# A tile's x split and its first FFN product made inside the attention program

**Profile.** How to read it: one execution, slowest core, us unless ns; L and a number is a source line. 1 busy time by engine, 2 the same in 40 slices (tenths; PEclk the granted TensorE clock), 3 DMA queues, 4 the chain that set the end, 5 groups by cost and what they waited for, 6 DMA issues and landing times.

```text
span 801.1 us, 15309 instructions
## 1 busy us (share of the span) xinstructions
PE 729.2 (91%) x4211; PEld 615.0 (77%) x4212; DVE 468.4 (58%) x1149; ACT 388.7 (49%) x830; POOL 241.8 (30%) x248
## 2 busy tenths in 40 slices
PE   3899999999987999999999999879999899989971
PEld 2788888888875788888888877668888788878851
DVE  3878788788854676767676765743512372615124
ACT  3778787888860233423232333253522472626246
POOL 1756666575735212443313111000100100000002
PEclk9999999999999999999999999999999999999995
DMA  6463636455305230101000001774711184434310
GB/s 161 117 151 98 164 92 155 110 141 125 97 9 169 59 119 28 66 27 65 26 13 26 13 27 54 249 253 158 264 54 40 60 292 166 164 126 163 134 40 7
DMA packets 36711, 85.77 MB, mean 107 GB/s; under 512 B 5232, under 2 KB 9328, under 8 KB 36656
## 3 DMA queue, kind: packets, MB, share of 16 engines
q1 hardware_dynamic: 32112, 73.81, 31.4%
q0 software_dynamic: 3680, 9.75, 3.2%
q10 hardware_dynamic: 864, 1.59, 0.6%
HBM read 69.04 MB, written 18.44 MB: 109 GB/s over the span
## 4 chain that ended last, share of the span: by engine, by line
PE 60%; DVE 3%; ACT 3%; issue 2%; ACTq 0%; POOL 0%; DVEq 0%; POOLq 0%
PE ffn_h_ps L1521 13%; PE ffn_h_ps L1553 13%; PE ffn_y_ps L1432 13%; PE ffn_h_ps L1412 11%; PE ffn_ct_ps L1536 2%; PE ffn_g_ps L1447 2%; PE ffn_ct_ps L1421 2%; PE ffn_h_ps L1576 1%; PE ffn_h_ps L1590 1%; PE ffn_h_ps L1491 1%; PE ffn_g_ps L1441 1%; ACT moe_hid L1056 1%; ACT moe_ht_hi L1060 1%; ACT w_hi L1076 1%; DVE w_raw L1151 0%
## 5 line engine op out<-in xcount | busy, mean ns | idle before, releaser
L970 POOL DMA_INDIRECT out<-moe_y,moe_token x27 | 30.2, 1118 | 260.3 <-ACT moe_y L1066 259.8
L1228 DVE TENSOR_TENSOR moe_ht_lo<-ffn_ct_ps,moe_ht_hi 128x1024 fp32r<-128x1024 f32 x27 | 33.0, 1223 | 84.5 <-ACT moe_ht_hi L1060 84.5
L379 DVE TENSOR_REDUCE att_neg_max<-att_s_ps 128x1 f32<-128x512 f32 (+3 forms) x112 | 58.0, 542 | 36.1 <-PE att_s_ps L484 21.2
L298 ACT CAST att_pt_hi<-att_t_ps 128x512 fp32r<-128x512 f32 (+2 forms) x128 | 58.0, 479 | 42.4 <-PE att_t_ps L508 37.3
L386 DVE TENSOR_TENSOR att_pt_lo<-att_t_ps,att_pt_hi 128x512 fp32r<-128x512 f32 (+2 forms) x128 | 66.6, 541 | 1.8 <-ACT att_pt_hi L298 1.4
L1521 PE MATMUL ffn_h_ps<-w_hi,moe_x_hi 128*128 x152 | 62.2, 409 | 4.1 <-DVE w_lo L1238 2.1
L1238 DVE TENSOR_TENSOR w_lo<-w_raw,w_hi 128x1024 f32 x48 | 55.6, 1220 | 17.3 <-ACT w_hi L1076 16.2
L1553 PE MATMUL ffn_h_ps<-w_hi,moe_ht_hi 128*128 x152 | 61.6, 405 | 2.5 <-DVE moe_ht_lo L1228 2.3
L489 PE MATMUL att_s_ps<-att_k_hi,att_q_st 128*128 128x512 f32 (+3 forms) x128 | 50.5, 396 | 12.9 <-DVE att_k_lo L395 12.2
L934 POOL DMA_INDIRECT routed<-ffn_row,ffn_place_u x18 | 18.8, 1046 | 139.7 <-DVE ffn_place_u L1215 123.3
L1056 ACT ACTIVATE moe_hid<-ffn_h_ps 128x1024 f32<-128x1024 f32 x27 | 27.8, 1029 | 68.2 <-PE ffn_h_ps L1521 61.8
(11 more groups left out here) (260 smaller groups left out, 1980.7 us busy)
## 6 DMA issues: line engine op xcount, KB each, us to landing
w_raw<-in_w SPq DMA_DIRECT2D x64, 512.0 KB, 5.5
att_k_raw<-in_kT SPq DMA_DIRECT2D x32, 288.0 KB, 4.5
att_q_raw<-in_qT SPq DMA_DIRECT2D x32, 288.0 KB, 4.3
moe_x_row<-routed SPq DMA_DIRECT2D x25, 258.0 KB, 3.2
routed<-ffn_padding SPq DMA_DIRECT2D x20, 258.0 KB, 5.1
att_v_raw<-in_v SPq DMA_DIRECT2D x32, 160.0 KB, 3.1
att_w_raw<-in_w_in SPq DMA_DIRECT2D x8, 256.0 KB, 4.3
att_w_raw<-in_w_out SPq DMA_DIRECT2D x8, 256.0 KB, 4.2
```

What stands on the lines that cost most here:

```text
L298: done = nc.scalar.copy(dst(pt_hi), src)
L379: done = v.tensor_reduce(neg_max[:, b, c:c + 1], score[u][:, c0:c0 + min(P * (i + 1), SEQ)], AX_X, ALU.max, negate=True)
L1228: v.tensor_tensor(ht_lo[:, :], ht_ps[:, :], ht_hi[:, :].bitcast(F32), ALU.subtract).then_inc(ht_lo_ready, 1)
```

**Old kernel.**

| what | value |
|---|---|
| time, median of 3 runs | 805.24 us (804.44 to 806.88) |
| the profiled execution: its time, its span | 803.02 us, 801.1 us |
| PE busy | 729.2 us (91%) |
| DVE, ACT, POOL busy | 468.4, 388.7, 241.8 us |
| PE in 240.00 to 244.40 us | busy 1.05 us |
| PE in 244.40 to 251.80 us | busy 7.40 us, granted clock 0.77 |
| PE in 251.80 to 258.50 us | busy 5.38 us, granted clock 1.00 |
| PE in 267.60 to 280.00 us | busy 12.40 of 12.40 us, granted clock 1.00 |
| tile 0's centring ends, DVE | 258.47 us |
| POOL issues the DMA behind its constants | 249.96 us |

**Reference program.**

```python
def attn(q, k, v):                       # 4 x 8 heads, 576 x 64, mask in blocks of 64
    s = mask(q @ k.T / 8)
    p = exp(s - max(s)); return (p / (sum(p) + 1e-9)) @ v
def moe(x, w_in, w_out, g_ln):           # x: 2304 x 512
    h = x @ w_in                         # 2304 x 1024
    sm = exp(h - max(h)); sm = sm / (sum(sm) + 1e-9)
    solu = h * sm
    ln = (solu - mean(solu)) / sqrt(var(solu) + 1e-6) * g_ln
    return ln @ w_out                    # 2304 x 512
def moe2(x, w_gate, w_output_gate, w1, w2):   # each token to its best expert of 8
    e = argmax(x @ w_gate)
    return gate(x) * (relu(x @ w1[e]) @ w2[e])
out = moe2(moe(attn(q, k, v), w_in, w_out, g_ln), ...)
```

**Change tried.** The score tile s_ps and three semaphores now outlive attention's program: the FFN gets s_ps as its h_ps. In attention's last pair POOL splits x of tile 0 into two new tiles, between the first half of v and the last weights. PE makes the first product of tile 0 from them in two halves of 12 matmuls, one (columns 0 to 511 of h) after the first of the last v products, the other behind attention's last transposes. In the FFN's program tile 0's split and product are gone; tile 1's product starts with the matmuls that need only the high part of x; ACT copies tile 0's transposed high part before tile 1's exponential; and DVE copies tile 2's x ahead of tile 0's centring.

```diff
...
         ident = const["ident"]
         half_sel = sb("half_sel", [P, P], F32R)
         mask_diag = sb("mask_diag", [P, MASK_BLOCK], F32R)
+        sb("line", [P, 16], F32)
+        ahead_hi, ahead_lo = (sb(f"ahead_{n}", [P, DC, P], F32R) for n in ("hi", "lo"))
+        x_first = xT[:, :].rearrange("p (c t) -> p c t", c=DC)[:, :, 0:P]
         half_raw, mask_raw = prob["D"][:, 0:P], prob["D"][:, P:P + MASK_BLOCK]
 
-        s_ps = psum("s_ps", [P, 4 * 512])
         t_ps = psum("t_ps", [P, 2, 512])
         o_lo = psum("o_lo", [P, 512])
         o_hi = psum("o_hi", [P, 512])
...
         pv_hi = [sem("pv_hi_0"), sem("pv_hi_1")]
         lo_copied, hi_copied = sem("lo_copied"), sem("hi_copied")
         LAST = PAIRS - 1
+        TILE_0_DONE = PAIRS - BATCH + 1
+        x_hi_ready, x_lo_ready, h_ready = ffn["x_hi_ready"], ffn["x_lo_ready"], ffn["h_ready"]
 
         def is_first(p):
             return type(p) is int and p == 0
...
                 wait_alone(pool, inverted, p + 1, walked)
                 g.tensor_copy(inv_wide[:, :, :], row_inv[:, b, 0:8].unsqueeze(2).broadcast_to([P, 8, HD])).then_inc(widened, 1)
 
+            def split_first():
+
+                g.tensor_copy(ahead_hi[:, :, :], x_first).then_inc(x_hi_ready, 1)
+                pool.wait_ge(x_hi_ready, 1)
+                g.tensor_tensor(ahead_lo[:, :, :], x_first, ahead_hi[:, :, :].bitcast(F32), ALU.subtract).then_inc(x_lo_ready, 1)
+
             def pair(p, b, *weights):
                 if not is_first(p):
                     widen(p - 1, 1 - b)
...
                     low_q(p + 1, 1 - b)
                     pool.wait_ge(q_split, p + 2)
                 split_v(0, p)
+                if not has(p + 1):
+                    pool.wait_ge(out_scaled, TILE_0_DONE)
+                    split_first()
                 split_weights(p, b, *weights)
                 split_v(1, p)
 
...
                     pair(2 * i + b, b)
             pair(LAST - 1, 0)
             pair(LAST, 1)
+            def first_product(n, unit):
+
+                pe.wait_ge(x_lo_ready, 1)
+                pe.wait_ge(exped[unit], PAIRS)
+                for k in range(DC):
+                    for a, (xs, ws) in enumerate(((ahead_hi, win_hi), (ahead_hi, win_lo), (ahead_lo, win_hi))):
+                        done = t.matmul(s_ps[:, n * 512:(n + 1) * 512], xs[:, k, :], ws[:, 2 * k + n, :],
+                                        start=(k == 0 and a == 0), stop=(k == DC - 1 and a == 2))
+                return done
+
+            pe.wait_ge(w_lo, FC)
             values_lo(0, LAST)
+            first_product(0, "C")
             values_hi(1, LAST, 0)
             values_hi(1, LAST, 1)
             values_lo(1, LAST)
             spread_inverse(LAST, 1, (lo_ready["L1"], PAIRS))
+            first_product(1, "L1").then_inc(h_ready, 1)
 
 
 TILES = TOKENS // P
...
         FROZEN = TILES // 2 - 1
         ready, frozen, first_masked = sem("ready"), sem("frozen"), sem("first_masked")
         first_known, turns_known = sem("first_known"), sem("turns_known")
-        x_hi_ready, x_lo_ready = sem("x_hi_ready"), sem("x_lo_ready")
-        h_ready, h_max, h_exp = sem("h_ready"), sem("h_max"), sem("h_exp")
+        x_hi_ready, x_lo_ready, h_ready = ffn["x_hi_ready"], ffn["x_lo_ready"], ffn["h_ready"]
+        h_max, h_exp = sem("h_max"), sem("h_exp")
         soft = sem("soft")
         SOFT = 8
         rstd_ready = sem("rstd_ready")
...
                 g.tensor_tensor(x_lo[:, b], xT[:, :, bass.ds(i * P, P)], x_hi[:, b].bitcast(F32),
                                 ALU.subtract).then_inc(x_lo_ready, 1)
 
-            split_x(0, 0)
             split_x(1, 1)
             g.memset(before_b[:, :], 1.0).then_inc(consts, 1)
             g.memset(ones_b[:, :], 1.0).then_inc(consts, 1)
...
                     nc.scalar.copy(w1_hi[:, 0, c, :], w_raw[:, FIRST_W1 + c, :]).then_inc(high, 1)
 
             exponential(0, 0)
-            exponential(1, 1)
             act.wait_ge(consts, CONSTS)
             highs(0, 0)
+            exponential(1, 1)
             exponential(2, 0)
             highs(1, 1)
             finish_row(0, 0, first=True)
...
                 if left > 1:
                     w_lows(s + 1, W1_CHUNKS)
 
-            high_x(0, 0, first=True)
             high_x(1, 1, first=True)
             maximum(0, 0)
+            high_x(2, 0)
             centre(0, 0)
-            high_x(2, 0)
             maximum(1, 1)
             dve.wait_ge(consts, CONSTS)
             lows(0, 0)
...
                                             start=(k == 0 and a == 0), stop=(k == DC - 1 and a == 2))
                 done.then_inc(h_ready, 1)
 
+            def up_high_first(i, b):
+
+                pe.wait_ge(x_hi_ready, i + 1)
+                for n in (0, 1):
+                    for k in range(DC):
+                        for ws in (win_hi, win_lo):
+                            t.matmul(h_ps[:, b, n * 512:(n + 1) * 512], x_hi[:, b, k, :], ws[:, 2 * k + n, :],
+                                     start=(k == 0 and ws is win_hi), stop=False)
+                    if n == 0:
+                        pe.wait_ge(x_lo_ready, i + 1)
+                    for k in range(DC):
+                        done = t.matmul(h_ps[:, b, n * 512:(n + 1) * 512], x_lo[:, b, k, :], win_hi[:, 2 * k + n, :],
+                                        start=False, stop=(k == DC - 1))
+                done.then_inc(h_ready, 1)
+
             def turn(i, b, first=False):
                 pe.wait_ge(soft, SOFT * (i + 1))
                 if not first:
...
                     done = t.matmul(g_ps[:, 3 * E:4 * E], ones_b[:, :], seen_b[:, :], start=True, stop=True)
                 done.then_inc(ranks, 1)
 
-            up(0, 0)
-            up(1, 1)
+            up_high_first(1, 1)
             pe.wait_ge(consts, CONSTS)
             pe.wait_ge(loads, 16)
             turn(0, 0, first=True)
...
         exp_w["low"] = ctx.enter_context(nc.semaphore("w_low"))
         with ExitStack() as shared:
             slot_sb = slot_buffers(nc, shared)
+        ffn = {n: ctx.enter_context(nc.semaphore("ffn_" + n)) for n in ("x_hi_ready", "x_lo_ready", "h_ready")}
+        score_ps = ctx.enter_context(nc.psum_tensor("score_ps", [P, 2 * F], F32))
         with ExitStack() as first:
             def sb1(name, shape, dt):
                 return first.enter_context(nc.sbuf_tensor(name, shape, dt))
...
```

More of the change, by code:

```diff
@@ L48, in wait_alone, with attention @@
     eng.sem_inc(walked, 1)
-def attention(nc, qT, kT, v, w_in, w_out, g_ln, xT, win_hi, win_lo, wout_hi, wout_lo, const):
+def attention(nc, qT, kT, v, w_in, w_out, g_ln, xT, win_hi, win_lo, wout_hi, wout_lo, const, s_ps, ffn):
     with ExitStack() as ctx:
@@ L636, in solu_and_experts @@
 def solu_and_experts(nc, w_gate, w1, w2, w_raw, routed, out, xT, win_hi, win_lo, wout_hi, wout_lo, table, const, exp_w,
-                     slot_sb):
+                     slot_sb, h_ps, ffn):
     ident = const["ident"]
@@ L729, in solu_and_experts @@
         small = w_raw[0:1, 2, 0:6 * SLOTS].rearrange("p (a s) -> p a s", a=6)
-        h_ps = psum("h_ps", [P, 2, F])
         ct_ps = psum("ct_ps", [P, F])
@@ L1660, in program @@
                        for half in (0, 1) for n in ("w2_hi", "w2_lo")]
-            attention(nc, qT, kT, v, w_in, w_out, g_ln, xT, *weights, const)
+            attention(nc, qT, kT, v, w_in, w_out, g_ln, xT, *weights, const, score_ps, ffn)
             exp_w |= {n: right(n, [P, 2, FIRST_W1, CHUNK], F32R) for n in ("w1_hi", "w1_lo")}
@@ L1664, in program @@
             xT_tiles = xT[:, :].rearrange("p (c t) -> p c t", c=DC)
-            solu_and_experts(nc, w_gate, w1, w2, w_raw, routed, out, xT_tiles, *weights, table, const, exp_w, slot_sb)
+            solu_and_experts(nc, w_gate, w1, w2, w_raw, routed, out, xT_tiles, *weights, table, const, exp_w, slot_sb,
+                             score_ps[:, :].rearrange("p (a n) -> p a n", a=2), ffn)
 def kernel(q, k, v, moe_w_in, moe_w_out, moe_g_ln, moe2_w_gate, moe2_w_output_gate, moe2_w1, moe2_w2):
```

**Predicted.** PE alone was taken to bound the FFN stage from tile 1's transposes on, at 267.58 us before and 260.8 us after, 6.7 us earlier. The sum was 805.24 - 6.7 = 798.5 us, range 796.0 to 801.8 us.

**After the run.** Run time went down by 0.69%.

The changed kernel takes 799.39 us (median of 7 runs, 797.24 to 802.77) against 805.56 us before (7 runs, 801.16 to 806.88): a ratio of 0.9931, 95% interval 0.9904 to 0.9959, so 3.3 to 7.7 us faster.

The account below looks back on a forecast made before the run.

Parts of the forecast that it names:

- The saved time is worth its full size, as PE works back to back from tile 1's transposes on.: From 267.58 us PE works back to back through the FFN stage, so nothing later gives back the 6.7 us.
- Where the first 5.7 us come from.: Tile 0's product ends at 245.3 us and its maximum starts at about 246.1 us, 5.7 us early.
- Half of the product fits into PE's wait for DVE.: Half of tile 0's product, 2.7 us, starts where PE waits 1.19 us; the last v products slip about 1.5 us.
- The next program waits for PE.: After attention, the FFN's program waits for PE's second half; if it doesn't, the gain is about 8.3 us.
- POOL's split costs nothing.: In attention's last pair, POOL's split of 1.9 us fits into its idle 2.37 us before the last weights, delaying nothing.
- The product at full clock takes 1.9 us less.: Tile 0's 24 matmuls took 7.36 us at a fallen clock, against 5.45 us for the same 24 at 274.15 us.
- tile 1 is transposed at once, its centring being done by then: In the FFN, the third product ends at 260.8 us and PE transposes tile 1 without waiting, 6.7 us earlier.
- the power that POOL computes ahead of tile 2's split: POOL's power takes 1.0 us, between DMA 1.2 and split 1.3, giving x_lo of tile 2 at 255.3 us.

**Why the prediction was right, and the step that missed.**

The main cause of the 6.2 us: PE makes tile 0's first product without waiting at the program boundary, partly in time in which it stood idle, and at full clock. With that move alone, the FFN's order left as it was, 5.50 us of the 6.22 us in the trace were there, and the timed ratio was 0.9898 (0.9852 to 0.9943). The prediction was 798.5 us; 799.39 us were measured. All positions below are counted from DVE's last subtraction in attention, since that came 1.38 us later in the profiled execution after the change, with a fall of the clock at 20 to 30 us (0.83 against 1.00), in a stretch whose instructions the change leaves as they were.

- **The saved time is worth its full size, as PE works back to back from tile 1's transposes on.** Right. Tile 1's transposes came 6.22 us earlier, and nothing gave it back: in the two traces PE's lead was 4.84 us there and still 4.83 us at 519.48 us of the execution before, deep in the experts' stage. The reason given, that PE alone bounds what follows, holds for the FFN stage only; among the experts PE waits for DVE, but as long as before (2.43 us in both ahead of that matmul). The medians differ by 805.56 - 799.39 = 6.17 us; with an interval of 3.3 to 7.7 us, that this comes so close to 6.22 us is luck. The two profiled executions alone differ by 3.6 us, because the clock fell at different places in them: 0.83 at 640 to 650 us before, and 0.83 or 0.84 at 20 to 30, 710 to 720 and 760 to 780 us after.
- **Where the first 5.7 us come from.** Right. Before, the way from PE's idle time to tile 0's maximum was 1.19 us idle + 3.27 us of v products and transposes + 3.35 us idle + 7.38 us product = 15.19 us. After, it is 2.85 us first half + 3.00 us of v products and transposes + 3.05 us second half + 0.77 us until DVE starts = 9.67 us. That is 5.52 us less; the other 0.16 us of the 5.68 us lie in where the two ways begin, 0.18 us ahead of DVE's subtraction before and 0.34 us ahead of it after.
- **Half of the product fits into PE's wait for DVE.** Right. With both halves behind the last transposes instead, the maximum came 1.34 us later. At tile 1's transposes 0.71 us of it showed, since DVE's copy of tile 2's x happened to be shorter in that execution (0.76 against 2.21 us).
- **The next program waits for PE.** Right, and shown: with both halves last, DVE had ended attention and stood idle 4.82 us until PE was done.
- **POOL's split costs nothing.** Right. It filled 1.9 us of 2.37 us of idle time, 0.47 us were left. The last weights start 6.61 us ahead of DVE's subtraction, as before, so neither they nor v are delayed.
- **The product at full clock takes 1.9 us less.** Right in kind, somewhat large in size: with six matmuls that nobody reads put into PE's gap in the kernel before, the product took 5.78 us against 7.38 us, 1.60 us less. In both executions in which PE had stood idle 3.35 us ahead of tile 0's product, the granted clock fell from its upper level (2.4 GHz) to the lower (1.2 GHz) in the gap or in the product (means 0.77 and 0.69 over it, 7.38 and 8.21 us for 24 matmuls). It stayed at 1.00 where the idle time was 2.23 us (5.78 us), and in the changed kernel with 0.80 us. The Trainium skill, "TensorE: Matmul & The Clock Gate", section "Part 1: The HAM clock gate", states that the clock is set by how busy PE has been recently; the product behind the gap, with and without the six matmuls, agrees. The length of one gap does not settle it, though. In the experts' stage the clock fell after a wait of 2.14 us in the kernel before and not after the same wait (2.13 us) in the changed one, and at another place it fell after a wait of 1.70 us in the changed kernel and not after the same wait (1.72 us) in the kernel before.
- **The step that failed: "tile 1 is transposed at once, its centring being done by then".** Tile 0's maximum, and POOL's low part of tile 2's x, on which tile 2's product waits, were within 0.1 us of the forecast, but tile 1's transposes came 0.56 us later than forecast (a gain of 6.22 instead of 6.78 us, rounded to 6.7 in the prediction). Tile 2's product took 5.74 and not 5.5 us, and then PE waited 0.34 us more for DVE's centring of tile 1. DVE was late because tile 0's centring had ended at 16.8 us and not at 16.0. The cause is a term that the sum left out: tile 2's copy of x, moved ahead of tile 0's centring, took 2.21 us. Before the change it took 0.42 us:

```profile
258.39 0.42 DVE L1134 CAST w_hi<-xT 128x512 fp32r<-128x512 f32 x1
```

After the change, lines of DVE and of POOL:

```profile
248.62 2.21 DVE L1158 CAST w_hi<-xT 128x512 fp32r<-128x512 f32 x1
```

```profile
249.59 0.97 POOL L912 MEMSET ffn_row<- 128x1032 f32 x1
250.51 0.37 POOL L913 IOTA ffn_expert_no<- 128x8 f32 x1
250.61 0.28 POOL L915 IOTA ffn_region_start<- 128x8 f32 x1
```

It ended at 250.83 us, 0.88 us behind ACT's exponential, beside POOL's row of memsets; POOL's small instructions at 250.5 us stretched too (0.37 us, against 0.15 before). With the copy put back behind the centring it took 0.50 us, and tile 1's transposes came 0.76 us earlier than with the change, PE without a wait. With the same order but an idle POOL, in the kernel before, the copy took 0.42 us. So its place on DVE alone does not make it long. It was long only beside POOL's memsets, and even there not always (0.76 us in the run with both halves of the product last). The Trainium skill, "SBUF — State Buffer", section "SBUF: two separate sides", states that VectorE, in its 2-port modes, and GpSimd share one pair of ports under an exclusive lock, so that the loser blocks fully; a copy that waits and then goes quickly fits that, though here it waited through several instructions of POOL. No run here separates such a lock from another cause.

That the miss was no larger is in part luck. The forecast counted 1.0 us for the power that POOL computes ahead of tile 2's split. It took 0.96 us, in the one of these kernels in which DVE had tile 0's variance ready only 0.15 us before it; it took 0.60 to 0.62 us in the three in which the variance was ready 0.85 us or more ahead (the move alone, the copy put back, both halves last). With the copy out of the way the transposes came at 23.83 us, 0.2 us ahead of the forecast 24.03.

- **The new order of the work in the FFN, which the forecast took into its positions and didn't price by itself.** ACT's high part of tile 0 ahead of tile 1's exponential, with the rest of the order, takes 1.30 us off the way from maximum to transposes when POOL is idle (14.50 against 15.80 us). Beside the moved product it was worth 0.72 us, while tile 2's copy took 2.21 us beside POOL, and 1.48 us with that copy put back (transposes at 23.83 against 25.31 us).

What stays open: with only the order changed and the product left where it was, the timed runs show 1.4 to 5.8 us, and the trace 0.5 us at tile 1's transposes. Where the clock falls differs from execution to execution, which may be the difference; no run here separates it. That the gap caused the fall in tile 0's product rests on two executions with the gap and one with the six matmuls in it.

**What to carry to other kernels.**

At a boundary that holds the next program back until PE is done, work of the next stage that needs only early results can be made ahead of it. It is worth what the engine no longer waits on both sides (here 1.19 us ahead of the last v products and 2.55 us at the boundary) plus the clock that the gap would have cost (about 1.5 us here: 7.38 us against 2.85 + 3.05). Count positions from a common event just ahead of the change: two traces of one kernel can differ by about as much as the part of an effect that one wants to see; here single falls of the clock moved them by about 1.4 to 1.7 us. When an instruction moves into idle time, look at what the engines beside it do then; DVE's copy took five times its length beside POOL's memsets.

**What the runs showed of the hardware.**

- PE's granted clock stood at 1.00 through its idle time of 3.35 us in the kernel before and fell within the first 0.9 us of the product behind it (0.90 over them, 0.50 over the next 3.2 us). With the new order alone it had fallen before that product began (0.75 over the gap, 240.85 to 244.19 us). In the one run with six matmuls that nobody reads in the gap, 1.63 us of work, it stayed at 1.00, and tile 1's transposes came 1.33 us earlier.
- A copy on DVE of 128x512 fp32 took 0.42 us beside an idle POOL, and also beside POOL's power in the kernel before. Beside other work of POOL it took 0.46, 0.50, 0.76 or 2.21 us. Where it took 2.21 us (the changed kernel) and where it took 0.76 us (both halves of the product last) it had started in the same place, 0.2 us before the end of POOL's split. In the second case three of POOL's memsets stretched instead: 0.37, 0.35 and 0.75 us, against 0.10, 0.10 and 0.53 us. Why the two went differently no run shows.
